# Gathering four tiles of the first expert, not two, ahead of the last two blocks' routing

**Profiler page.** The page is one execution under the profiler, slowest core; times in us unless marked ns, Lnnn a source line. Parts: engine busy times, 40 slices in busy tenths (PEclk is TensorE's granted clock), DMA queues, the critical chain, the costliest instruction groups (busy, mean ns, idle before and its releaser), DMA issues.

```text
span 1026.5 us, 18128 instructions
## 1 busy us (share of the span) xinstructions
PE 976.3 (95%) x6148; PEld 843.2 (82%) x6149; DVE 308.8 (30%) x749; ACT 354.7 (35%) x728; POOL 302.2 (29%) x318
## 2 busy tenths in 40 slices
PE   4799999999999999999999999993999999999997
PEld 3688888888889888888988889972788888888875
DVE  4422323223322322332332211532532322222221
ACT  4655343343343243343343322340422322222221
POOL 4677222322322232231332333221222222222222
PEclk9799999999999999999999999997899999999999
DMA  7821021421412322151241003130521111111111
GB/s 262 313 92 54 25 77 55 55 78 39 66 46 76 63 49 78 55 55 39 87 28 50 1 33 103 57 81 19 175 75 43 41 33 45 47 42 41 41 41 43
DMA packets 31257, 69.35 MB, mean 68 GB/s; under 512 B 5343, under 2 KB 9439, under 8 KB 31168
## 3 DMA queue, kind: packets, MB, share of 16 engines
q1 hardware_dynamic: 22064, 48.29, 18.3%
q0 software_dynamic: 5904, 13.57, 4.3%
q10 hardware_dynamic: 3200, 6.34, 1.9%
HBM read 55.43 MB, written 13.02 MB: 67 GB/s over the span
## 4 chain that ended last, share of the span: by engine, by line
PE 89%; DMA 6%; issue 1%; DVE 1%; ACT 1%; POOL 1%; SPq 0%; POOLq 0%; ACTq 0%; DVEq 0%
PE bank L1257 26%; PE bank L1243 26%; PE bank L1454 13%; PE bank L1323 13%; DMA token_lists<-token,slot 3%; PE bank L1228 2%; PE bank L1204 2%; DMA q_in<-q_t 2%; PE bank L1465 2%; PE bank L1288 2%; PE bank L1214 1%; PE bank L1312 1%; PE bank L1271 1%; DVE row_sum L884 0%; ACT q_bd L633 0%
## 5 line engine op out<-in xcount | busy, mean ns | idle before, releaser
L558 POOL TENSOR_TENSOR g_lo<-g_raw,g_hi 128x384 fp32r<-128x384 f32 x128 | 131.4, 1026 | 414.5 <-ACT g_hi L767 402.9
L730 ACT ACTIVATE sig<-bank 128x384 f32<-128x384 f32 x128 | 62.8, 491 | 351.5 <-PE bank L1243 351.3
L900 DVE SCALAR_TENSOR_TENSOR g_raw<-sig,bank 128x384 f32<-128x384 f32 x128 | 70.9, 554 | 365.2 <-ACT sig L730 360.0
L1243 PE MATMUL bank<-x_hi,w_hi 128*128 128x384 f32 x512 | 177.7, 347 | 0.0
L1243 PE MATMUL bank<-x_lo,w_hi 128*128 128x384 f32 x512 | 172.2, 336 | 1.0 <-issue 1.0
L1243 PE MATMUL bank<-x_hi,w_lo 128*128 128x384 f32 x512 | 173.2, 338 | 0.0
L1257 PE MATMUL bank<-w_hi,g_hi 128*128 128x512 f32 x384 | 156.7, 408 | 1.3 <-POOL g_lo L558 1.3
L1257 PE MATMUL bank<-w_hi,g_lo 128*128 128x512 f32 x384 | 151.2, 394 | 0.0
L1257 PE MATMUL bank<-w_lo,g_hi 128*128 128x512 f32 x384 | 150.9, 393 | 0.0
L1243 PEld LDWEIGHTS bank<-x_hi,w_hi 128*128 128x128 f32 x512 | 96.6, 189 | 5.2
L1243 PEld LDWEIGHTS bank<-x_lo,w_hi 128*128 128x128 f32 x512 | 96.7, 189 | 3.2
(11 more groups left out here) (165 smaller groups left out, 1251.4 us busy)
## 6 DMA issues: line engine op xcount, KB each, us to landing
k_in<-k_ctx SPq DMA_DIRECT2D x32, 384.0 KB, 4.4
v_in<-v_ctx SPq DMA_DIRECT2D x32, 384.0 KB, 3.2
w_raw<-w SPq DMA_DIRECT2D x8, 1024.0 KB, 5.5
token_rows<-y_sb ACTq DMA_DIRECT2D x8, 774.0 KB
q_in<-q_t SPq DMA_DIRECT2D x32, 192.0 KB, 3.4
w_raw<-w_in SPq DMA_DIRECT2D x4, 1024.0 KB, 7.1
w_raw<-w_out SPq DMA_DIRECT2D x4, 1024.0 KB, 8.7
list_id<-token_lists POOLq DMA_DIRECT2D x28, 0.5 KB, 2.3
```

Source lines behind the costliest of these rows:

```text
L558: eng.tensor_tensor(g_lo[:, f % 2, :], g_raw[:, f % 2, :], g_hi[:, f % 2, :].bitcast(F32), ALU.subtract).then_inc(g_split, 1)
L730: eng.activation(sig[:, f % 2, :], h_bank[f % 2][:, 0:BLOCK], ACT.Tanh, scale=0.5)\
L900: eng.scalar_tensor_tensor(out=g, in0=s, scalar=1.0, in1=h_bank[f % 2][:, 0:BLOCK], op0=ALU.add, op1=ALU.mult).then_inc(g_done, 1)
L1243: mm = eng.matmul(h_bank[f % 2][:, 0:BLOCK], a, b, start=(k == 0 and n == 0), stop=(k == KC - 1 and n == 2))
```

**Timings so far.**

- median of 3 executions: 1028.82 us (1027.89 to 1030.62)
- the profiled execution's own time: 1028.19 us
- its span in the profile: 1026.5 us
- TensorE (PE) busy: 976.3 us, 95% of the span
- ScalarE (ACT) busy: 354.7 us, 35%
- VectorE (DVE) busy: 308.8 us, 30%
- GpSimd (POOL) busy: 302.2 us, 29%

**Computes.**

```python
# 1. attention in chunks of 32 queries over a window of 56 keys and 8 memory keys
out[:, :, c_start:c_end] = softmax(scale * q_c @ k_full.T) @ v_full
# 2. a dense layer, 512 -> 2048 -> 512
h = x @ w_in;  x = (h * sigmoid(h)) @ w_out
# 3. eight experts, 512 -> 1024 -> 512, each token goes to one
logits = x @ w_gate + modality_bias[modality_id]
e_idx = argmax(logits);  gate_w = softmax(logits)[e_idx]
out[mask_e] = gate_w * (relu(x[mask_e] @ w1[e]) @ w2[e])
```

**Change tried.**

`EARLY` becomes 4, and a new `SOON = 2` takes its place where the first two tiles are meant. The early branch is now taken if the first expert has over 512 tokens in the first six blocks (before: over 256). GpSimd then:

- loads four tiles' numbers in slot 2 of step 8, not two;
- gathers tile 2 behind `g_lo` of slot 12 and tile 3 behind `g_lo` of slot 14 of step 8 (`gather_ahead` from `START_SLOTS`), the latter right ahead of the first of block 7's three list DMAs;
- scatters tile 0 ahead of its wait for all lists, and has no tile to load or gather between that wait and `ids_ahead(1, 1)`, which loads the numbers of tile 4.

TensorE transposes the rows of tile 2 ahead of `down(0, 0)`, not behind it. Nothing is changed on ScalarE, SyncE and VectorE but the threshold.

```diff
-EARLY = 2
+EARLY = 4
+SOON = 2
...
+            def gather_ahead(j, i, among=TOKENS + 1):
+
+                eng.wait_ge(xs_split, j + 1)
+                eng.wait_ge(gate_kept, j + 1)
+                gather(j + 2, i + 2, among)
...
                     if isinstance(it, int) and it == BLOCKS and f == 5:
                         with eng.If(known[0] > 0):
-                            for j in range(EARLY):
+                            for j in range(SOON):
                                 gather(j, j, SURE * BLOCK)
...
+                    if isinstance(it, int) and it == BLOCKS and f - 1 in START_SLOTS:
+                        j = START_SLOTS.index(f - 1)
+                        with eng.If(known[0] > 0):
+                            gather_ahead(j, j, SURE * BLOCK)
                     if route and f == FC - 2:
                         list_tokens(it, 0)
...
+            with eng.If(known[0] > 0):
+                scatter(0, 0)
             blocks_listed(BLOCKS)
             with eng.If(known[0] > 0):
-
-                first_ids(EARLY)
+                eng.wait_ge(offsets_ready, 1)
             with eng.If(known[0] < 1):
                 first_rows(0)
                 eng.wait_ge(offsets_ready, 1)
                 load_ids(1, 1)
                 gather(1, 1)
                 load_ids(2, 2)
...
-
+                gather_ahead(0, 0)
+                ids_ahead(0, 0)
+                gather_ahead(1, 1)
+                scatter(0, 0)
             last = []
...
-            gather_ahead(0, 0)
-            eng.wait_ge(offsets_ready, 1)
-            ids_ahead(0, 0)
-            gather_ahead(1, 1)
-            scatter(0, 0)
             ids_ahead(1, 1)
...
                     with eng.If(known[0] > 0):
                         eng.wait_ge(lo_split, FIRST_PIECES + HALF_PIECES)
-                        eng.wait_ge(xs_split, EARLY)
+                        eng.wait_ge(xs_split, SOON)
                         up_half(0, 0, 0, 0)
...
             up(1, 1)
-            down(0, 0)
             with eng.If(known[0] > 0):
                 transpose_rows(2, 2)
+            down(0, 0)
             transpose_hidden(1, 1)
```

More of the change, by code:

```diff
@@ L518, in blocks_listed, with scatter, ids_ahead @@
                 eng.wait_ge(rows_stored, 16 * n)
+            def gather_ahead(j, i, among=TOKENS + 1):
+                eng.wait_ge(xs_split, j + 1)
+                eng.wait_ge(gate_kept, j + 1)
+                gather(j + 2, i + 2, among)
+            def scatter(j, i):
+                alone(eng, scaled, j + 1)
+                eng.indirect_dma_start(out=out, in_=y_out[:, i % 2, :], in_offset=None,
+                                       out_offset=bass.IndirectOffsetOnAxis(ap=list_id[:, i % QUAD, :], axis=0),
+                                       bounds_check=TOKENS - 1, oob_is_err=False).then_inc(stored[i % 2], 16)
+            def ids_ahead(j, i):
+                if not isinstance(j, int) or j >= 1:
+                    alone(eng, stored[(i + 1) % 2], gathers(j - 1, i + 1))
+                load_ids(j + 3, i + 3)
             def rest_of_first(pieces):
```

**Estimate beforehand.** TensorE bounds the kernel, so only its hole, a 16.5 us wait for gathered rows, can be gained; 20.66 - 0.1 - 0.15 - 0.9 = 19.5 us off, new median 1009.3 us; forecast 1007.5 to 1011.5, range 1007.2 to 1015.

**Effect.** Run time went down by 1.4%.

| | before | this |
|---|---|---|
| median of 4 executions | 1028.92 us (1027.89 to 1030.62) | 1014.25 us (1011.44 to 1017.2) |
| profiled execution | 1028.19 us, span 1026.5 | 1014.22 us, span 1012.6 |
| TensorE busy | 976.3 us | 976.3 us |

The ratio is 0.9856 with an interval of 0.9825 to 0.9887: 14.7 us faster, where 19.5 were forecast. TensorE's busy time is the same in both, so what went away is idle time. The time is 5 us above the forecast, at the upper end of the range given, and the four executions are 5.8 us apart where those before are 2.7.

A forecast was written before the change was run, and what follows sets the result against it.

The forecast's parts named there:

- The cost of what the change adds: Losses set against the gain: 0.1 at the last `g_lo`, 0.15 at `xs_lo` of tile 2, 0.9 at tile 4.
- rival 1: Hole returns smaller at tile 4: tile 3's gather holds up lists by 3.5 us, tile 4's DMAs slow; 1012 to 1016; chance 0.24.
- The hole and what replaces it: TensorE's 16.5 us wait for tile 2's gathered rows goes; tile 3's transposes come 20.66 us earlier.
- the period of 12.54 us: Time between the transposes of tiles 3 and 4 without any wait, used to place tile 3's transposes in the new order.
- rival 2: Tile 0's scatter queues behind block 8's list writes, landing 5 us behind them; TensorE waits 6 to 7 us; 1017; chance 0.09.
- Slot 2, costed at nothing: Two more number loads on GpSimd in slot 2 of step 8 lie far ahead of TensorE's use of `g_lo`; nothing.
- s: Delay of block 7's list writes from tile 3's gather issued ahead of them: 1.5 us, range 1.2 to 3.5.
- Tile 4, a wait of 0.9: Tile 4's rows, held up by block 8's lists, come late for TensorE's transposes: 0.9 us, range 0 to 2.8.
- mild form of rival 2: Tile 0's scatter, issued before the lists land, can't report before them; by itself it costs the sum nothing.
- 1.83 us for exactly this effect at tile 2: Tile 2's up product ran at low clock behind the hole, 7.53 against 5.70 us; counted within the gain of 20.66.

The follow-up runs named there:

- e0_after: The changed kernel run again with nothing edited, on another chip run than the first result; 1007.37 us, ratio 0.9837 to the kernel before.
- e10: The changed kernel with four more register loads on GpSimd ahead of the number loads of slot 2 of step 8; 1010.6 us, ratio 0.9862.
- e11: The changed kernel with four register loads ahead of slot 2's number loads, and tiles 2 and 3 loaded in slots 7 and 8; 1009.18 us, ratio 0.9858.
- e5_behind: The changed kernel with tile 3's rows gathered behind block 7's three list DMAs, not ahead of them; 1007.09 us, ratio 0.9843.
- e1_slot: The changed kernel with the numbers of tiles 2 and 3 loaded in slots 7 and 8 of step 8, not in slot 2; 1008.4 us, ratio 0.9828.
- e8_shift: The changed kernel with four unused bytes per partition behind `list_id`, no instruction differing; 1005.68 us, ratio 0.9821.
- e2: The changed kernel with a buffer of its own for tile 4's numbers, placed among the other buffers; 1005.94 us, ratio 0.9814.
- e3: The changed kernel with tiles 2 and 3 loaded in slots 7 and 8 and an own buffer for tile 4's numbers; 1007.09 us, ratio 0.9819.
- e6: The changed kernel with loads in slots 7 and 8, tile 4's own buffer among the others, tile 3's gather behind block 7's lists; 1006.34 us, ratio 0.9822.
- e7: The changed kernel with a buffer of its own for tile 4's numbers, placed behind all other buffers; 1008.14 us, ratio 0.9845.
- e9: The changed kernel with ten more register loads on GpSimd ahead of the load of tile 4's numbers; 1010.9 us, ratio 0.9867.

**Why the prediction was right, and where it was off.**

The mechanism of the gain was right, and its size nearly. The cost of what the change adds was put at 1.15 us, and it was 5.8, with 1.34 more from the clock. That the time still lies in the range is luck in part: the range went up to 1015 for rival 1, which didn't happen, and the forecast proper, 1007.5 to 1011.5, was missed.

**The hole and what replaces it: right.** The branch is taken, tile 2's rows are there, and the period of 12.54 us gives the size of what goes. e0_after has it without disturbance: about 16.5 expected from that chip's hole, 17.0 measured. Of the signs given ahead, the wait of 16.5 is gone, the gathers come at 665.68 and 674.04 (664 and 672.7, with the 1.40 that all is late), and tile 4's transposes come past 725, as was said for rivals 1 and 2.

**Slot 2, costed at nothing: wrong, and the term is 1.0 to 1.25 us.** The step argued from the distance between loads and use in the one execution where two loads stood there. That cover was 618.77 - 617.33 = 1.4 us (first matmul of the second product of that slot, end of `g_lo`), and two loads take 2.27. 2.27 - 1.4 = 0.9; 0.96 were measured. The rows were in the trace before; I took "two slots later" as distance and didn't read the times. e0_after shows the same code with the wait absent when the loads start sooner, e10 and e11 show that it is these two loads.

**s, the delay of block 7's lists, 1.5: mis-sized, it is about 0.2, and its 0.25 us of cost weren't there.** The third issue came at 679.20, 1.3 behind 676.49 once the 1.40 by which all is late are taken off. But VectorE's cast behind the lists (685 to 707 us)

```profile
692.32 0.17 DVE L960 CAST token<-token_f 128x3 int32<-128x3 f32 x1 [2.83 <-DMA token_lists<-token,slot]
```

came at 692.32, with the lists landed at 679.20 + 13.0 = 692.2; before, they landed at 676.49 + 14.09 = 690.58 and the cast came at 690.70, so 0.2 of the delay is left. e5_behind points the same way. The last `g_lo` was done at 677.73, and the last second product took it up at 678.01; `xs_lo` of tile 2 was made from 703.07 on, and up of tile 2 wanted it at 705.99.

**Tile 4, a wait of 0.9: mis-sized, the event is 4.55.** The place was as forecast, and that its rows come too late for TensorE. What held the load of its numbers was not: the forecast had the lists last, and it was the scatter. Four things were off:

- The scatter took 6.6 us to land and not 2.8, so the numbers' load came at 715.95, where 713.2 was forecast (714.6 with the 1.4). The scatter was issued at 708.04, 4.0 us ahead of the lists' landing at 712.0. How much of its time follows from that shows when the runs are set side by side (us; landings as issue plus time to landing):

  | run | lists landed | scatter of tile 0 issued | took | landed behind the lists |
  |---|---|---|---|---|
  | e1_slot | 706.9 | 706.94 | 2.7 | 2.8 |
  | e0_after | 705.0 | 704.43 | 2.7 | 2.1 |
  | e5_behind | 705.2 | 703.91 | 3.4 | 2.1 |
  | e8_shift | 706.0 | 704.42 | 3.7 | 2.1 |
  | e11_late2_slot | 708.1 | 706.48 | 3.9 | 2.2 |
  | the first profile | 712.0 | 708.04 | 6.6 | 2.6 |

  The six others with this scatter (e2, e3, e6, e7, e9, e10) fit in: 2.7 to 3.7 us long, 2.0 to 2.6 behind the lists. So a scatter issued ahead of the lists' landing reports 2.0 to 2.6 us behind it, however early it was issued. This is the mild form of rival 2, read from twelve profiles; no run moved the lists alone. Other traffic can do it too: in e3_both the scatter of tile 1 took 6.4 us beside a weight chunk, with no list open.
- The load took 6.1 us to the gather's issue, where 5.4 was the slow figure, and the gather 3.4 (725.5), near its fast one. The wait is 1.40.
- Behind it came 1.13 us of idle time ahead of the down product. It is put down to `w_lo`, but in e0_after that product starts at 722.07 while `w_lo` is made until 724.47, so it doesn't wait for that. TensorE's queue reads two values of the table there. Its records of line 310, 724 to 728 us:

```profile
L310 PEldq TENSOR_LOAD <-tab x2: 295/434/573, 725.6 to 726.6; - x2
```

and in e0_after, 719 to 724 us (no loads there; those for this product ran from 718.5 on, ahead of tile 4's transposes at 721.72):

```profile
L310 PEldq TENSOR_LOAD <-tab x2: 299/428/556, 718.5 to 719.5; - x2
```

  With the queue ahead they are hidden behind matmuls; with the queue waiting for a DMA they stand on the path.
- The clock fell to its lower level behind that, from about 728.3 to 731.7, and the down product took 7.43 - 5.61 = 1.8 us more. The sum had 1.83 us for exactly this effect at tile 2, and none for the wait that it forecast itself at tile 4.

1.40 + 1.13 + 1.8 = 4.3 of the 4.55. e9_late4 shows all of it from a late load alone.

**The clock at 688 to 694: no term at all, and it cost 0.59 + 0.75 = 1.34 us.** That it varies is shown: e5_behind and e9_late4 have no low clock there (1.00 in each stretch from 684 to 696 us), e0_after 6.8 us of it, e1_slot 10. What selects among them was not found, so that it belongs to this change is not shown.

**The sum again.** 20.66 - 1.25 (slot 2 and the small shift with it) - 1.34 (clock) - 4.55 (tile 4) = 13.5 us; the spans differ by 13.9.

**The rivals.** Rival 1 named 1012 to 1016 and the time fell there, but not by its mechanism: the lists were not held up. Rival 2 named the mechanism, the scatter behind the list writes, but saw it as 5 us behind their landing and the wait at 6 to 7 us; it was 2.6 us, and the wait 1.40. Its sign, a load more than 5 us behind the lists' landing, doesn't hold either: they landed at 712.0, 3.9 ahead of the load, where the forecast had 1.49. By the rule of the Trainium skill's page "DMA: Bandwidth & Descriptors", section "Queues, rings and completion order", which the prediction had cited, the scatter can't report ahead of the lists. The trace agrees: its data had moved by 710.5, the lists landed at 712.0 and it reported at 714.6, and in none of the twelve profiles did it report ahead of them. The further 2.0 to 2.6 us behind the lists' landing the rule doesn't give.

**What stays open.**

Whether a buffer of its own for tile 4's numbers would cure the wait on the first chip. Where e3_both and e7_own_last have one, the load follows the lists' landing by 1.5 us. An estimate from that: 712.0 + 1.5 = 713.5, and with the 6.1 and 3.4 us that the load and the gather took the rows would be there at 723.0, 1 us before TensorE wanted them (725.55 - 1.40 = 724.15). It was run only where neither was late. Why the last of the three list DMAs takes 14.09 and 14.97 us in the earlier trace rows, 13.0 and 15.1 in the changed kernel beside them, and 10.3 and 12.5 in e0_after. What sets how long the clock is low in the routing stretch. A version of the kernel that covers both waits on the first chip (e3_both) was run only where they don't arise.

**What to carry to other kernels.**

Read the cover of a step in microseconds from the rows, from the end of what is made to the first use, before costing an addition to it at nothing: here 1.4 us of cover met 2.27 us of loads. A wait on TensorE can have two riders: the register loads that its queue could otherwise do ahead, and the product behind it at half the clock; a wait of 1.4 us cost 4.6, and one of 2.0 us in e10_late2, with the second rider alone, 3.6. And where a wait hangs on the landing of small writes, run the unchanged kernel beside each experiment, as one chip may show a wait that another hasn't.

**What the runs showed of the hardware that was not expected.**

**Four bytes move the pace of matmuls.** With one 4-byte buffer ahead of the gathered rows' buffers a tile takes 12.47 us instead of 12.54. Matmuls of 512 columns, those of `w_hi` with `xs_lo`, from 760 to 970 us (columns: count, busy us, mean ns), e0_after and then e8_shift:

```profile
L1327 PE MATMUL bank<-w_hi,xs_lo 128*128 128x512 f32 x132 | 52.3, 396 | 0.0
```

```profile
L1328 PE MATMUL bank<-w_hi,xs_lo 128*128 128x512 f32 x135 | 53.3, 395 | 0.0
```

An up product of 24 takes 5.58 us in the chain instead of 5.61 or 5.62, and the down product as much less: 0.07 us a tile, 0.6%. An experiment that adds a buffer therefore measures its place too; placed last (e7_own_last) the period stayed at 12.54. Which of the buffers behind it matters was not tried.

**An indirect DMA's issue beside VectorE.** The gathers of tiles 2 and 3 took GpSimd 1.29 and 1.30 us, the scatter of tile 1 at 723.50 took 1.45; the gathers of the earlier trace rows took 1.05 and 1.07. Beside the long ones VectorE runs `w_lo<-w_raw,w_hi` (L839), whose two inputs are both in SBUF; at 674.04 it has 0.41 us left to run, and the issue is 0.25 longer. The scatters that run beside `hid_lo<-bank,hid_hi` (L1038), with one input in PSUM, stay at 0.98 to 1.02 us. The longest is a gather at 806.61, beside the last of a row of eight `w_lo` that ends 1.1 us later: 1.98 us.

The Trainium skill's page "SBUF — State Buffer", section "SBUF: two separate sides", which the prediction had cited, says that a VectorE instruction with two SBUF inputs contends with a GpSimd instruction that reads SBUF, and this agrees. The prediction took from it that GpSimd can't write its descriptors; the section ties that to VectorE's two-port modes, which it says a `tensor_tensor` like L839 hasn't. The bound of 0.4 us drawn from it was not exceeded (0.25).
